# Recurrence in steps of four head pairs by half a batch, with the first gated MLP started one step earlier

## What was changed

A step is now four head pairs (two in each `x`) of half a batch, 384 tokens; there are still 8 steps. The state at the end of the first half is kept in `carry` and used by the next step. The diagonal and level 1 are one slot (`first`) with one masked copy: even queries stand unmultiplied beside odd ones in one moving operand of 64 columns, and bonus keys are made by ScalarE. `pack` runs after every step. MLP1 starts in step 1, so 56 tiles lie beside the recurrence, and it has seven blocks of 384 or 512 columns instead of six of 512 (112 tiles instead of 96). Matmuls of the recurrence work on 48 rows or columns of a head instead of 64. The weights of MLP1 are loaded one slice after each slot of steps 0 and 1, and are split two slices to a place from the end of step 0 on. The constants have a semaphore each.

```diff
-NSUM = NC - 1
-DIAG, TURN, UPDATE, OUTPUT = 0, NL + 1, NL + 2, NL + 3
-NSLOT = NL + 4
+FIRST, TOP, TURN, UPDATE, OUTPUT = 0, NL - 1, NL, NL + 1, NL + 2
+NSLOT = NL + 3
+SEG = S // 2
+NCS = SEG // C
+NSTEP = 2 * B
+BLOCKS1 = (384, 512, 512, 512, 384, 384, 384)
+BLOCKS2 = (512,) * 6
-NMIX = NPLACE * (NSTEP - 2)
+NMIX = NPLACE * (NSTEP - 1)
...
-                    n = NPLACE * (s - 2) + i - 1
+                    n = NPLACE * (s - 1) + i - 1
...
-            for n in range(4):
-                load_slice(n)
             for x in range(2):
-                load_v(0, x)
-            for n in range(4, NF1):
+                load_rk(1, x)
+                load_w(1, x)
+            for n in range(NF1):
+                sp.wait_ge(s_slot[1], 2 + n // 2 if n < 14 else 8)
                 load_slice(n)
             for s in range(1, NSTEP + 1):
-                if s % 2 == 0:
-                    pack(s // 2 - 1)
+                pack(s - 1)
...
+                for n in ((0, 1), range(2, 9), range(9, NF1))[s] if s < 3 else ():
+                    fill_lo(n)
...
+            def first(s, x):
+                r_at, k_at, e_at = place_of(s, x), decay_at(x), EVEN_R + x
+                pe.wait_ge(s_bonus[x], 3 * (s + 1))
+                if s:
+                    pe.wait_ge(s_yev, 4 * (s - 1) + 2 * (x + 1))
                 for c in range(NT):
                     for h in range(2):
                         for g in range(2):
                             at = c * P + g * C
+                            queries = AP(rkwd, HP * h * WID + r_at + at + 1, [[WID, D], [e_at - r_at - 1, 2], [2, HALF]])
+                            last = nc.tensor.matmul(att_ps[x][half(g), h, c * C:(c + 1) * C],
+                                                    cols(head(h), k_at + at, C), queries, start=True, stop=True)
                 last.then_inc(s_slot[x], 1)
...
                             last = nc.tensor.matmul(
-                                h_ps[i][:, 0:TB], weights(second, f, wp, half * DM + k * P), XS[x_buffer(t)][:, xp, k, :],
+                                h_ps[i][:, 0:w], weights(second, f, wp, half * DM + k * P), XS[x_buffer(t)][:, xp, k, 0:w],
                                 start=(p == 0 and k == 0), stop=(p == 2 and k == KT - 1))
...
+            def take_first(s, x):
+                dve.wait_ge(s_slot[x], NSLOT * s + FIRST + 1)
+                nc.vector.copy_predicated(
+                    AP(A[x], 1, [[2 * NT * C, P], [NT * C, 2], [C, NT], [-1, 2], [2, HALF]]),
+                    AP(first_mask, 0, [[C, P], [0, 2], [0, NT], [HALF, 2], [1, HALF]]),
+                    AP(att_ps[x], 0, [[1024, P], [512, 2], [C, NT], [HALF, 2], [1, HALF]])).then_inc(s_taken[x], 1)
...
+            def bonus(s, x):
+                r_at, k_at, e_at = place_of(s, x), decay_at(x), EVEN_R + x
+                act.wait_ge(s_rk[(2 * s + x) % 4], 16 * uses(s))
                 if s:
+                    act.wait_ge(s_sum[x], sums_before(s))
+                for a in range(2):
+                    j, at = 2 * x + a, a * SEG
+                    dst = AP(rkwd, e_at + at, [[WID, P], [k_at + 1 - e_at, 2], [2, SEG // 2]])
+                    src = AP(rkwd, r_at + at, [[WID, P], [S + 1, 2], [2, SEG // 2]])
+                    nc.scalar.activation(dst, src, ACT.Copy, scale=u_sb[:, j:j + 1]).then_inc(s_bonus[x], 1)
+                nc.scalar.activation(AP(rkwd, k_at, [[WID, P], [2, S // 2]]), AP(rkwd, r_at + S, [[WID, P], [2, S // 2]]),
+                                     ACT.Copy).then_inc(s_bonus[x], 1)
...
+                if s == 0 and i > 5 or s == 1 and i < 6:
+                    j = NPLACE * s + i - 6
+                    fill_hi(2 * j)
+                    fill_hi(2 * j + 1)
+                if s == 1 and i == 0:
+                    split_hi(0)
```

More of the change, by code:

```diff
@@ L27 @@
 TB = 512
-NBLK = TOK // TB
+BLOCKS1 = (384, 512, 512, 512, 384, 384, 384)
+BLOCKS2 = (512,) * 6
+BLOCKS = BLOCKS1 + BLOCKS2
+STARTS = tuple(sum(BLOCKS1[:t]) for t in range(len(BLOCKS1))) + tuple(sum(BLOCKS2[:t]) for t in range(len(BLOCKS2)))
+NB1, NB2 = len(BLOCKS1), len(BLOCKS2)
 F1, F2 = 2048, 1536
 NF1, NF2 = F1 // P, F2 // P
-N1 = NBLK * NF1
-NALL = N1 + NBLK * NF2
+N1 = NB1 * NF1
+NALL = N1 + NB2 * NF2
 WS1 = 2 * DM
@@ L73, in build @@
             with ExitStack() as at:
-                rkw = [alloc(at, f"rkw{i}", [P, 3 * S]) for i in range(4)]
-                A = [alloc(at, f"A{x}", [P, 2, NT, C]) for x in range(2)]
[L76 to L80, removed]
+                EVEN_R = 4 * 3 * S
+                DECAY = EVEN_R + S
+                WID = DECAY + 2 * S
+                CHUNK_AT = S - HP + D
+                rkwd = alloc(at, "rkwd", [P, WID])
+                A = [alloc(at, f"A{x}", [P, 2, NT, C]) for x in range(2)]
+                Y3 = alloc(at, "Y3", [P, SEG])
+                carry = [alloc(at, f"carry{x}", [P, 2, D]) for x in range(2)]
+                mask = alloc(at, "mask", [P, NL - 2, HALF], i32)
+                first_mask = alloc(at, "first_mask", [P, 2, HALF], i32)
                 u_sb = alloc(at, "u_sb", [P, NPAIR])
@@ L102, in build @@
                 h_ps = [h_last] + [pm.enter_context(nc.psum_tensor(f"h_ps{i}", [P, 512], fp32)) for i in range(1, 4)]
-        s_u, s_const = sem("u_loaded"), sem("const_loaded")
+        s_u, s_first, s_mask, s_ident = (sem(f"{n}_loaded") for n in ("u", "first_mask", "mask", "ident"))
         s_rk = [sem(f"rk_loaded{i}") for i in range(4)]
@@ L111, in build @@
         s_t = [sem(f"decays_ready{x}") for x in range(2)]
-        s_ru = [sem(f"bonus_queries_ready{x}") for x in range(2)]
+        s_bonus = [sem(f"bonus_ready{x}") for x in range(2)]
         s_slot = [sem(f"slot_done{x}") for x in range(2)]
@@ L170, in w1_tiles_below, with place_of, uses, decay_at @@
             return -(-(m + 1) * WS2 // WS1)
-        def side(t, row, first, L, n, width, inner=1, rows=P):
-            return AP(t, row * t.shape[1] + first, [[t.shape[1], rows], [2 * L, n], [inner, width]])
+        def place_of(s, x):
+            return (2 * s + x) % 4 * 3 * S
+        def uses(s):
+            return s // 2 + 1
+        def decay_at(x):
+            return DECAY + x * S
+        def cols(rows, at, n):
+            return rkwd[rows, at:at + n]
+        def head(h):
+            return slice(HP * h, HP * h + D)
+        def half(g):
+            return slice(C * g, C * (g + 1))
+        def sums_before(s):
+            return sum(SUMS) * (s // 2) + SUMS[0] * (s % 2)
         def places():
@@ L248, in _ @@
                 load_slice(n)
-            for t in range(NBLK):
+            for t in range(NB2):
                 for k in range(KT):
-                    sp.wait_ge(s_ev, KT * (NBLK + t) + k + 1)
+                    sp.wait_ge(s_ev, KT * (NB1 + t) + k + 1)
                     sp.dma_start(out_d[:, k, t * TB:(t + 1) * TB], X[:, k, t * TB:(t + 1) * TB]).then_inc(s_out, 16)
-            sp.wait_ge(s_out, 16 * KT * NBLK)
+            sp.wait_ge(s_out, 16 * KT * NB2)
         @block.gpsimd
@@ new lines, in first, with level @@
+                            last = nc.tensor.matmul(att_ps[x][half(g), h, c * C:(c + 1) * C],
+                                                    cols(head(h), k_at + at, C), queries, start=True, stop=True)
+                last.then_inc(s_slot[x], 1)
+            def level(s, x, slot):
+                r_at, L = place_of(s, x), LEVELS[slot]
+                pe.wait_ge(s_taken[x], NTAKEN * s + slot)
+                pe.wait_ge(s_up[x], NL * s + slot)
+                for c in range(NT):
+                    for h in range(2):
+                        for g in range(2):
+                            at = r_at + c * P + g * C
+                            queries = AP(rkwd, HP * h * WID + at + L, [[WID, D], [2 * L, HALF // L], [1, L]])
+                            n = HALF
+                            last = nc.tensor.matmul(att_ps[x][half(g), h, c * n:(c + 1) * n],
+                                                    cols(head(h), S + at, C), queries, start=True, stop=True)
@@ L343, in updates @@
                         for h in range(2):
                             at = c * P + HP * h
-                            last = nc.tensor.matmul(att_ps[x][HP * h:HP * (h + 1), g, c * HP:(c + 1) * HP],
-                                                    decay[x][tokens, at:at + HP],
-                                                    rkv[tokens, 2 * S + at:2 * S + at + HP], start=True, stop=True)
+                            last = nc.tensor.matmul(att_ps[x][head(h), g, c * D:(c + 1) * D],
+                                                    cols(half(g), k_at + at, D), cols(half(g), v_at + at, D),
+                                                    start=True, stop=True)
@@ L361, in outputs @@
                                                     start=(c == 0), stop=False, skip_group_check=True)
                 last.then_inc(s_local, 1)
-                pe.wait_ge(s_local, p + 1)
```

(132 more changed lines are left out.)

256 lines of the change are left out of this document (107 added, 149 removed).

## The computation

```python
# B, H, S, D = 4, 8, 768, 48; r, k, v, w, u are float32, w is between 0.8 and 0.95
for t in range(S):
    cur = einsum('bhd,bhe->bhde', u[None] * kt, vt)
    y[:, :, t] = einsum('bhd,bhde->bhe', rt, state + cur)
    state = wt[:, :, :, None] * state + einsum('bhd,bhe->bhde', kt, vt)
x = y.transpose(0, 2, 1, 3).reshape(3072, 384)
h = x @ w_in                                   # 384 x 2048
x = (h * clip(h + 3, 0, 6) / 6) @ w_out        # 2048 x 384   (MLP1)
out = ((x @ w_a) * (x @ w_b)) @ w_out2         # 384 x 1536, 1536 x 384   (MLP2)
```

## Where the time went without the edit

| | |
|---|---|
| time, median of 3 runs | 1096.53 us (1093.18 to 1098.6) |
| the profiled execution | 1093.05 us, span 1091.3 us |
| PE busy | 1038.2 us, 95% |
| DVE / ACT / POOL busy | 462.2 / 331.6 / 111.8 us |
| mean granted TensorE clock | 0.968 |

### Its profile

One profiled execution on the slowest core, in us unless ns is written; L12 is line 12 of the kernel. 1 busy time (PEld: TensorE's weight loads), 2 busy tenths in 40 slices (PEclk: granted clock), 3 DMA queues, 4 the chain that ended last, 5 costly groups with the idle time before them and its releaser, 6 DMA issues.

```text
span 1091.3 us, 26487 instructions
## 1 busy us (share of the span) xinstructions
PE 1038.2 (95%) x12056; PEld 851.0 (78%) x12056; DVE 462.2 (42%) x742; ACT 331.6 (30%) x517; POOL 111.8 (10%) x129
## 2 busy tenths in 40 slices
PE   4767999999999999999999999999999999999998
PEld 4666778787877787788888888888888888888886
DVE  5476866675657574343333322222222222222221
ACT  1213433333243323433334442122222212222222
POOL 2055430202020200100000330000000000000000
PEclk8657999999999999999999999999999999999999
DMA  9423030213021011000001210000000000000000
GB/s 316 161 84 111 22 117 4 94 38 103 19 69 63 3 32 37 21 1 1 1 1 62 92 63 1 1 29 1 1 29 1 29 1 1 29 1 1 29 1 29
DMA packets 14991, 46.28 MB, mean 42 GB/s; under 512 B 2336, under 2 KB 2464, under 8 KB 14880
## 3 DMA queue, kind: packets, MB, share of 16 engines
q1 hardware_dynamic: 14880, 44.59, 11.9%
HBM read 38.68 MB, written 4.72 MB: 40 GB/s over the span
## 4 chain that ended last, share of the span: by engine, by line
PE 90%; DVE 4%; issue 3%; ACT 1%; DMA 1%; SPq 1%; ACTq 0%
PE h_ps L396 46%; PE acc_ps L411 31%; PE att_ps L318 7%; PE att_ps L367 2%; DVE rkw L477 2%; PE att_ps L359 1%; PE att_ps L331 1%; DVE A L462 1%; PE att_ps L345 1%; DMA ident<-ident_in 1%; SPq L211 1%; DVE rkw L490 1%; DMA X<-Y 0%; DVE XS L498 0%; ACT act L623 0%
## 5 line engine op out<-in xcount | busy, mean ns | idle before, releaser
L396 PE MATMUL h_ps<-XS,W_rest 128*128 128x512 f32 x1080 | 258.3, 392 | 0.0
L396 PEld LDWEIGHTS h_ps<-XS,W_rest 128*128 128x128 f32 x1080 | 202.8, 188 | 45.7
L396 PE MATMUL h_ps<-XS,W 128*128 128x512 f32 x864 | 221.6, 401 | 4.5 <-ACT XS L611 2.3
L411 PE MATMUL acc_ps<-G,W 128*128 128x512 f32 x864 | 217.5, 396 | 1.3 <-ACT X L642 1.3
L513 DVE TENSOR_TENSOR G<-act,G 128x512 fp32r<-128x512 f32 x168 | 117.1, 697 | 190.6 <-ACT G L635 190.6
L396 PEld LDWEIGHTS h_ps<-XS,W 128*128 128x128 f32 x864 | 159.7, 189 | 40.9 <-ACT XS L611 2.7
L411 PEld LDWEIGHTS acc_ps<-G,W 128*128 128x128 f32 x864 | 160.8, 188 | 38.8 <-ACT G L635 1.7
L508 DVE TENSOR_TENSOR act<-act,h_ps 128x512 f32<-128x512 f32 x72 | 49.5, 688 | 290.0 <-ACT act L625 290.0
L635 ACT ACTIVATE G<-act 128x512 fp32r<-128x512 f32 x168 | 106.1, 632 | 199.5 <-PE acc_ps L411 132.5
L411 PE MATMUL acc_ps<-G,W_rest 128*128 128x512 f32 x540 | 134.1, 393 | 0.8 <-DVE G L513 0.8
L625 ACT ACTIVATE act<-h_ps 128x512 f32<-128x512 f32 x72 | 43.0, 597 | 285.0 <-PE h_ps L396 285.0
(11 more groups left out here) (38 smaller groups left out, 486.4 us busy)
## 6 DMA issues: line engine op xcount, KB each, us to landing
rkw<-rkw_in SPq DMA_DIRECT2D x16, 768.0 KB, 6.1
rkw<-rkw_in SPq DMA_DIRECT2D x16, 384.0 KB, 6.6
W_raw<-w_in SPq DMA_DIRECT2D x16, 384.0 KB, 9.2
rkw<-v_in SPq DMA_DIRECT2D x16, 384.0 KB, 4.5
W_rest_raw<-w_in SPq DMA_DIRECT2D x10, 576.0 KB, 3.7
out<-X SPq DMA_DIRECT2D x18, 256.0 KB, 2.2
X<-Y SPq DMA_DIRECT2D x24, 48.0 KB, 2.1
W_first_raw<-w_in SPq DMA_DIRECT2D x2, 576.0 KB, 4.1
```

The costliest lines, as they stand in the source:

```text
L396: last = nc.tensor.matmul(h_ps[i][:, 0:TB], weights(second, f, wp, half * DM + k * P), XS[x_buffer(t)][:, xp, k, :], start=(p == 0 and k = ...
L411: last = nc.tensor.matmul(acc_ps[:, k, 0:TB], weights(second, f, wp, at + k * P), G[buffer(n)][:, gp, :], start=(f == 0 and p == 0), stop= ...
```

## A guess before measuring

TensorE's instruction stream was taken to bound the kernel from the first MLP tile, TensorE-VectorE exchange steps 0 and 1. Terms 20 + 11.5 + 4 - 12 gave about 24 us less: 1072 us, range 1056 to 1090.

## Timing with the edit

The kernel now needs 2.9% less time.

| | before | after |
|---|---|---|
| time, median | 1095.32 us (1093.18 to 1098.6, 4 runs) | 1063.73 us (1061.93 to 1065.11, 4 runs) |
| ratio | | 0.9708, 95% interval 0.9678 to 0.9738 |
| span of the profiled execution | 1091.3 us | 1062.1 us |
| PE busy | 1038.2 us | 1022.5 us |
| mean granted TensorE clock | 0.968 | 0.987 |

What follows compares the result with a forecast made beforehand.

Steps and rivals of the forecast that it cites:

- The earlier start: Step 1 takes in eight MLP1 tiles: 42 us plus 33 us behind the recurrence becomes 55 us, 20 us gained.
- The slot that is gone: One slot less per step: 1.6 us in each of seven mixed steps, 11.5 us, plus 4 us in step 0.
- The narrow blocks: MLP1's 1,152 matmuls of 384 columns for 864 of 512 cost 5 to 18 us, taken as 12.
- VectorE beside narrow tiles: VectorE comes near its limit beside MLP1's narrow tiles; no term, but the reason the range reaches further up.

## Review

### Why the prediction was right, and where its terms were off

The forecast was 1072 us with a range of 1056 to 1090; measured were 1063.7 us. Direction and range held, and the gain of 31.6 us by the medians was larger than the 24 us forecast.

**The main cause.** Two parts of the change, of like size, make the gain. Cutting the merged first slot in two again, at the cost of the old diagonal and level 1, gave 1086.71 us, 23.0 us more. Beginning MLP1 in step 2 again, with the same blocks, gave 1081.04 us, 17.3 us more. With both undone the kernel took 1100.81 us against 1094.61 before the change: the two gains overlap by about 3 us, which the noise could make, and the rest of the change costs about 6 us. 37.1 - 6.2 gives the 30.9 us by which the changed kernel is faster than that run of the kernel before.

**The earlier start: right in size, half of its reason missing.** The forecast said that step 1, then bound by the exchange between TensorE and VectorE, could take in MLP tiles worth 33 us for 13 us of its own length, 20 us gained. The step grew from 42.3 to 50.6 us and the tiles moved forward are worth 24.9 us, as the first block is 384 columns wide: 16.6 us by the trace, 17.3 and 14.1 us in the two pairs of runs. Of the room that the tiles found in step 1, 6.5 us were TensorE's idle time. Another 11.6 us came from the recurrence's own matmuls, which ran faster once TensorE was kept busy: the granted clock of the step rose from 0.56 to 0.83. The forecast had read the low clock but gave it no part; its number for a mixed step, taken from later steps at a clock near 1.00, held it unnamed.

**The slot that is gone: right in kind, too small.** The forecast counted TensorE's instruction records, 1.64 us in each of the seven mixed steps (those that also hold MLP1 tiles), and 4 us in step 0, 15.5 us in all. Cut in two, the slot cost 3.3 us in step 0 and 18.7 us in the seven mixed steps, 2.7 us each. Records are 11.5 of these; 2.9 us are idle time, as the old second slot came behind the hidden tile and left VectorE one projection to hide in, and 4.3 us are matmuls that ran slower. The trace of before shows the wait, 0.40 to 0.45 us in each of steps 3 to 7, under busy shares near 99%. The idle 0.85 us that follow in steps 4 and 6 are another matter: there VectorE ends its split of the next block of `X`, on which the hidden tile waits, and this stop did not go with the slot.

**The narrow blocks: wrong.** The forecast charged 12 us, between 5 and 18, on the ground that weight loads were busy 188 ns each and might be a floor. A 384-column matmul with its load takes 173 ns (289 in a window of 50 us, with a load record of 173 ns beside each), so 1,152 of them are 199.3 us where 864 of 512 columns at 230 ns were 198.7. Whole kernels with six blocks of 512 were 3.8 us slower in one pair and 4.2 us faster in the other: under the forecast's 5 us both times, and without a direction.

**Luck in the sum.** The charge of 12 us for the matmuls was false (0.6 us by their pace), and the slot was priced 7.5 us too low; both made the forecast gain too small. The early start was priced 2.7 us too high, and the overlap of 3.2 us and the 6.2 us of the rest were not in the sum at all. 19.5 against 12.1 us leaves an error of 7 us in a sum whose terms were off by 32.

**Not in the sum.** The first matmul came 2.9 us earlier, since it no longer waits for the last of the constants. The rest of the change cost these 2.9 us and 6 more in the run with both parts undone. Its place in the traces is the mixed steps 2 to 7 (338.2 us against 331.8 with six blocks). 4.7 us of that is TensorE waiting before a block's first tile, where VectorE's split of the block ends; this reading of the trace was not isolated by a run, and part of it comes from the cut slot itself. In the changed kernel the same stop takes 4.9 us in three places, before the change 1.7 us in two.

**VectorE beside narrow tiles.** The forecast feared it as a reason for a longer time. PE did wait 8.3 us for VectorE's multiplies in steps 1 and 2. With GpSimd's subtraction for the weights cut from 768 to 8 columns (the low part of MLP1's weights is left out) the multiplies fell from 1425 to 963 ns on average and the kernel took 1053.49 us. In step 2 the wait fell from 4.2 to 0.8 us, so there VectorE had not too much to do but was slowed. Step 2 became 6.8 us shorter, half of it by the wait and half by matmuls at a higher granted clock, 1.00 for 0.93. In step 1 the wait of 4.1 us stayed.

### What to carry to other kernels

Price a slot that goes away by its records plus the wait that its place in the order makes and the slower matmuls behind it; look at the place in every step of the timeline, since a busy share of 99% hides half a microsecond per step. A phase bound by exchanges can take in independent matmuls, even narrow ones: here step 1 grew by 8.3 us for 112 matmuls that take 19.4 us elsewhere. Read the granted clock of such a phase, since a good part of the room can be its low clock. An engine that is off the path can still set the pace by slowing another's operations.

### What the runs showed of the hardware

**The 188 ns record of a weight load was no floor.** It reads 188 ns beside 512-column matmuls and 173 ns beside 384-column ones, so it moves with the stream. How far below 173 ns it can go no run here shows; in that window the loads were busy all of the 50 us.

**GpSimd slows VectorE by kind of operand.** Beside GpSimd's fills a multiply of two SBUF operands took up to 2.27 us for 0.95, and the subtraction for G 1.03 for 0.56, while the operations with one operand in PSUM stayed (mask copy 682 ns, gate 547 ns in both runs). The Trainium skill, page "GPSIMD Engine Reference", section "Specifications", says that GpSimd shares its SBUF interfaces with VectorE and contends with instructions that have two SBUF inputs. The trace agrees, and with the fills cut the slowing is gone.

**A short stop can be followed by slow matmuls.** At the block change in step 5 of the changed kernel PE stood 1.70 us, and the nine 512-column matmuls behind it took 3.34 us where they take 2.37 otherwise:

```profile
257.66 2.37 PE L432 MATMUL h_ps<-XS,W 128*128 128x512 f32 x9
...
265.60 3.34 PE L432 MATMUL h_ps<-XS,W 128*128 128x512 f32 x9 [1.70 <-issue]
268.74 2.84 PE L447 MATMUL acc_ps<-G,W 128*128 128x512 f32 x9
```

The granted clock of 250 to 300 us is 0.97 where its neighbours show 1.00. That step is 56.2 us long, those beside it 52.2 and 51.9 us. It does not follow each time: behind the stops of 1.54 us in step 3 and 1.70 us in step 7 the nine matmuls took 2.33 and 2.34 us. The stop itself ends as VectorE's split of the next block does (263.36 + 2.13 us in step 5). The slot that is gone is not its cause: with the slot cut in two the stops in steps 3 and 7 took 1.80 and 1.81 us, before the change those in steps 4 and 6 took 0.85 us.

**The clock in the records and the pace can differ.** In step 0 of the changed kernel the records grant 1.00 up to 50 us, and yet 48 records of small matmuls take 1.50 us there, and 0.90 us in later steps. Before the change the pace in step 0 was much the same, 44 of them in 1.49 us, with 0.56 granted from 20 to 50 us.
